# Attention on exactly 64 keys a chunk: units of 128 queries and 8 heads, many small matmuls in three bursts a tile

### Which function is being tuned?

```python
# attention: chunks of 32 queries; keys are 8 memory keys and the tokens from 16 before to 8 behind the chunk
for c in range(S // 32):
    keys = concat(mem_k, k[max(0, 32*c - 16) : min(S, 32*c + 40)])
    vals = concat(mem_v, v[max(0, 32*c - 16) : min(S, 32*c + 40)])
    s = (q[32*c : 32*c + 32] @ keys.T) / sqrt(64)
    a = exp(s - max(s)); a = a / (sum(a) + 1e-9)
    out[32*c : 32*c + 32] = a @ vals
x = out with its 8 heads side by side                       # (4, 768, 512)
# gated layer
gate = sigmoid(causal convolution of x over 5 tokens, channel by channel)
y = ((gate * (x @ w_val)) @ w_out)                          # 512 to 512 to 512
# feed-forward layer
n = (y - mean) / sqrt(var + 1e-6) * g_ln
result = y + relu(n @ w_ch1) @ w_ch2                        # 512 to 2048 to 512
```

### What was edited?

A unit is now 128 queries (4 chunks) and all 8 heads, so a tile has 3 units. Each chunk's scores are a matmul of their own, 64 rows by 32 columns of the array, against exactly 64 keys: 32 for a unit. Keys and values are laid out on the host by pairs of chunks (96 keys a pair), and `pv` takes 16 matmuls, one for each pair and head. Keys outside the sequence are masked by a VectorE memset of the scores in the first and last unit of a sequence. A main tile has three bursts, at steps 0, 5 and 10, each `pv` of one unit and `qk` of the next; attention is 5 units (1 2/3 tiles) ahead. The first convolution tap moves to ScalarE, the convolution is done in two parts, normalized rows share memory with the gate, and 12 of 24 weight pieces are split during main tile 0. The loop over tiles is unrolled in the program.

The core of the diff, with added and kept lines only; what they replace is in the functions above.

```diff
+CPU = P // CHUNK
+UNITS = NT * SUB
+WIN = LEFT + CHUNK + RIGHT + NMEM
+PAIR = LEFT + 2 * CHUNK + RIGHT + NMEM
+HH = H // 2
+assert WIN == 2 * CHUNK and PAIR == 3 * CHUNK and TILE == SUB * P
+
+
+EARLY = 3 * KB
+PIECES = 2 * KB + NB
+RING = 4
+STAGE = RING + SUB
+
+
+BURST = {0: 0, 5: 1, 10: 2}
+INV_AT = {1: 0, 6: 1, 11: 2}
+PT_AT = {2: 0, 7: 1, 12: 2}
+CONV_A = {1: [0], 3: [1, 2], 4: [3]}
+CONV_B = {5: [0, 1], 6: [2, 3]}
+SIGMOID = {6: [0, 1], 7: [2, 3]}
+VAL_AT = {6: 0, 7: 1, 8: 2, 9: 3}
+Y_AT = {11: 0, 12: 1, 13: 2}
+MOMENTS = {12: 0, 13: 1, 14: 2}
+NORM_AT = {13: [0], 14: [1, 2]}
+COLS = [slice(0, 2 * P), slice(2 * P, TILE)]
...
+        qs = [sb(f"q_{r}", [P, HH, P]) for r in range(2)]
+        ks = [sb(f"k_{r}", [P, HH, 2 * PAIR]) for r in range(2)]
+        vs = [sb(f"v_{r}", [PAIR, 2, H, D]) for r in range(2)]
+        probs = [sb(f"probs_{r}", [P, H, WIN]) for r in range(2)]
+        probs_t = sb("probs_t", [PAIR, 2, H, 2 * CHUNK])
...
+        def scores_of(U):
+
+            return z if U in (1, 3) else scores
...
+            load_qk(0)
+            load_qk(1)
+            load_v(0)
+            sp.dma_start(conv[:], conv_t).then_inc(conv_here, 16)
+            sp.dma_start(g_ln[:], g_t).then_inc(gain_here, 16)
+            for n in range(KB):
+                load_piece(n)
+            load_qk(2)
+            load_v(1)
+            sp.dma_start(ident[:], ident_in).then_inc(ident_here, 16)
+            for n in range(KB, STAGE):
+                load_piece(n)
+            load_v(2)
+            load_qk(3)
+            for n in range(STAGE, EARLY):
+                load_piece(n)
+            load_v(3)
+            load_qk(4)
+            load_v(4)
+            load_qk(5)
+            for J in range(RING - 1):
+                load_w2(J)
+            for n in range(EARLY, EARLY + SUB):
+                load_piece(n)
+            for t in range(NT):
                 for s in range(NB):
+                    load_w2(NB * t + s + RING - 1)
+                    if t == 0 and EARLY + SUB + s < PIECES:
+                        load_piece(EARLY + SUB + s)
+                    if s - 1 in BURST:
+                        U = SUB * (t + 1) + 1 + BURST[s - 1]
+                        load_v(U + 2)
+                        load_qk(U + 3)
+                    if s == 0 and t == 0:
+                        load_v(5)
+                        load_qk(6)
+                    elif s == 0:
+                        store(t - 1)
+            store(NT - 1)
+            sp.wait_ge(y_out[0], 16 * SUB * NT // 2)
+            sp.wait_ge(y_out[1], 16 * SUB * NT // 2)
 
...
+            def qk(U):
+                if U >= UNITS:
+                    return
+                pe.wait_ge(qk_in[U % 2], 32 * (U // 2 + 1))
+                wait(pe, exp_done, U - 1 if U < 5 else U)
+                for hh in range(HH):
+                    for c in range(CPU):
+                        for half in range(2):
+                            rows, keys = slice(half * D, (half + 1) * D), c // 2 * PAIR + c % 2 * CHUNK
+                            last = pe.matmul(
+                                scores_of(U)[c * CHUNK:(c + 1) * CHUNK, half, hh * WIN:(hh + 1) * WIN],
+                                qs[U % 2][rows, hh, c * CHUNK:(c + 1) * CHUNK], ks[U % 2][rows, hh, keys:keys + WIN],
+                                start=True, stop=True)
                 last.then_inc(qk_done, 1)
 
+            def pv(U):
+                if U >= UNITS:
+                    return
+                n, g = divmod(U, SUB)
+                pe.wait_ge(v_in[U % 2], 16 * (U // 2 + 1))
                 pe.wait_ge(pt_done, U + 1)
                 wait(pe, xraw_done, U)
+                if g == 0 and n > 0:
+                    pe.wait_ge(h_done, KB * n if n > 1 else 1)
+                for cp in range(2):
+                    for h in range(H):
+                        part, col = D * (h % 2), P * (h // 2) + 2 * CHUNK * cp
+                        last = pe.matmul(m1[part:part + D, col:col + 2 * CHUNK], vs[U % 2][:, cp, h, :],
+                                         probs_t[:, cp, h, :], start=True, stop=True)
                 last.then_inc(pv_done, 1)
 
...
+            qk(0)
+            qk(1)
+            qk(2)
+            pv(0)
+            pv(1)
+            pv(2)
+            for j in range(KB):
+                val(0, j)
+            qk(3)
+            for s in range(SUB):
+                project(0, s)
+            pv(3)
+            qk(4)
+            for s in range(SUB):
+                transpose_xn(0, s)
+            for t in range(NT):
+                n = t + 1
                 for s in range(NB):
+                    up(t, s)
+                    if s in BURST:
+                        pv(SUB * n + 1 + BURST[s])
+                        qk(SUB * n + 2 + BURST[s])
+                    if n < NT:
+                        if s in VAL_AT:
+                            val(n, VAL_AT[s])
+                        if s in Y_AT:
+                            project(n, Y_AT[s])
+                        if s == NB - 1:
+                            for sub in range(SUB):
+                                transpose_xn(n, sub)
+                    if s > 0:
+                        down(t, s - 1)
+                down(t, NB - 1)
 
...
+            def exps(U):
+                if U >= UNITS:
+                    return
                 act.wait_ge(neg_done, U + 1)
                 wait(act, pt_done, U - 1)
+                for h in range(H):
+                    last = act.activation(probs[U % 2][:, h, :],
+                                          scores_of(U)[:, h // HH, h % HH * WIN:(h % HH + 1) * WIN], ACT.Exp,
+                                          bias=neg_max[:, U % 2, h:h + 1], scale=SCALE,
+                                          accum_out=row_sum[:, U % 2, h:h + 1])
                 last.then_inc(exp_done, 1)
 
...
+            def first_tap(n, part):
+                act.wait_ge(xraw_done, SUB * n + 2 + part)
+                if part == 0:
+                    act.wait_ge(halo_done, n + 1)
+                    wait(act, xt_done, SUB * n)
+                    if n == 0:
+                        act.wait_ge(conv_here, 16)
+                for j in range(KB):
+                    last = act.activation(gate(j, COLS[part]), x_raw[:, j, COLS[part]], ACT.Copy, scale=conv[:, j, 0:1])
...
+            exps(0)
+            exps(1)
+            split_hi(0)
+            split_hi(1)
+            exps(2)
+            split_hi(2)
+            split_hi(3)
+            round_x(0)
+            round_x(1)
+            first_tap(0, 0)
+            round_x(2)
+            first_tap(0, 1)
+            for n in range(KB, STAGE):
+                split_hi(n)
+            for j in range(KB):
+                gate_sigmoid(0, j)
+            for j in range(KB):
+                round_h(0, j)
+            for n in range(STAGE, 2 * KB):
+                split_hi(n)
+            exps(3)
+            for n in range(2 * KB, EARLY):
+                split_hi(n)
+            for s in range(SUB):
+                y_to_sbuf(0, s)
+            round_x(3)
+            exps(4)
+            for s in range(SUB):
+                round_xt(0, s)
+            for t in range(NT):
+                n = t + 1
                 for s in range(NB):
+                    relu_hi(t, s)
+                    split_w2_hi(NB * t + s)
+                    if t == 0 and EARLY + s < PIECES:
+                        split_hi(EARLY + s)
+                    if s in BURST:
+                        round_x(SUB * n + 1 + BURST[s])
+                        exps(SUB * n + 2 + BURST[s])
+                    if n == NT:
+                        continue
+                    if s == 0 or s == 5:
+                        first_tap(n, 0 if s == 0 else 1)
+                    for j in SIGMOID.get(s, ()):
+                        gate_sigmoid(n, j)
+                    if s in VAL_AT:
+                        round_h(n, VAL_AT[s])
+                    if s in Y_AT:
+                        y_to_sbuf(n, Y_AT[s])
+                    if s == NB - 1:
                         for sub in range(SUB):
+                            round_xt(n, sub)
 
...
+            def transpose_probs(U):
+                if U >= UNITS:
+                    return
                 dve.wait_ge(norm_done, U + 1)
+                wait(dve, pv_done, U)
+                if U == 0:
+                    dve.wait_ge(zero_done, 1)
+                for c in range(CPU):
+                    pair, odd = divmod(c, 2)
+                    for b in range(2):
+                        row, col = CHUNK * (odd + b), CHUNK * odd
+                        last = dve.transpose(probs_t[row:row + CHUNK, pair, :, col:col + CHUNK],
+                                             probs[U % 2][c * CHUNK:(c + 1) * CHUNK, :, b * CHUNK:(b + 1) * CHUNK])
                 last.then_inc(pt_done, 1)
 
...
+            halo(0)
+            maxes(0)
+            maxes(1)
+            inverses(0)
```

(281 more changed lines are left out.)

489 lines of the change are left out of this document (168 added, 321 removed).

### Where does the old version spend its time?

One profiled execution on the slowest core, in us unless ns is written; L12 is line 12 of the kernel. 1 busy time (PEld: TensorE's weight loads), 2 busy tenths in 40 slices (PEclk: granted clock), 3 DMA queues, 4 the chain that ended last, 5 costly groups with the idle time before them and its releaser, 6 DMA issues.

```text
span 843.7 us, 14202 instructions
## 1 busy us (share of the span) xinstructions
PE 810.9 (96%) x4544; PEld 716.4 (85%) x4544; DVE 502.6 (60%) x1227; ACT 335.6 (40%) x976; POOL 320.1 (38%) x316
## 2 busy tenths in 40 slices
PE   5698799999999999999999999999999999999997
PEld 5586698889988898889988889889988899898996
DVE  4988836793668826795478935688277951122111
ACT  4856544423443254434444335432444342222221
POOL 1425344343434244352444434342443523232332
PEclk9997999999999999999999999999999999999999
DMA  7653032124221143113321242221431131113221
GB/s 208 207 147 92 24 91 79 51 63 139 84 61 57 52 143 108 40 50 118 103 73 47 63 141 79 66 57 60 141 100 39 52 100 38 51 51 101 62 63 38
DMA packets 45442, 70.41 MB, mean 83 GB/s; under 512 B 6258, under 2 KB 18686, under 8 KB 45364
## 3 DMA queue, kind: packets, MB, share of 16 engines
q1 hardware_dynamic: 45340, 69.42, 27.6%
q10 hardware_dynamic: 24, 0.02, 0.0%
HBM read 63.12 MB, written 6.29 MB: 82 GB/s over the span
## 4 chain that ended last, share of the span: by engine, by line
PE 89%; DVE 5%; issue 2%; SPq 1%; ACT 1%; DMA 1%; POOL 0%; POOLq 0%; DVEq 0%; ACTq 0%
PE acc L296 11%; PE z L296 11%; PE z L297 11%; PE z L298 11%; PE acc L298 11%; PE acc L297 10%; PE m L296 5%; PE scores L310 5%; PE m L298 5%; PE m L297 5%; PE side L334 3%; DVE w_lo L565 1%; DVE gate L623 1%; DMA k<-in_k_t 1%; DVE row_max L572 0%
## 5 line engine op out<-in xcount | busy, mean ns | idle before, releaser
L715 POOL TENSOR_TENSOR w<-w_raw,w 128x512 fp32r<-128x512 f32 x128 | 166.4, 1300 | 238.0 <-ACT w L461 238.0
L296 PE MATMUL z<-xt_hi,w_hi 128*128 128x384 f32 x512 | 178.0, 348 | 3.5 <-issue 1.9
L298 PE MATMUL z<-xt_hi,w_lo 128*128 128x384 f32 x512 | 173.5, 339 | 0.0
L297 PE MATMUL z<-xt_lo,w_hi 128*128 128x384 f32 x512 | 173.4, 339 | 0.0
L661 DVE SCALAR_TENSOR_TENSOR hid_lo<-z,hid_hi 128x384 fp32r<-128x384 f32 x128 | 71.2, 556 | 158.2 <-ACT hid_hi L517 158.0
L722 POOL TENSOR_TENSOR probs<-probs,row_inv 96x512 f32<-96x512 f32 x64 | 66.5, 1039 | 252.7 <-DVE row_inv L583 252.7
L296 PE MATMUL acc<-w,hid_hi 128*128 128x512 f32 x384 | 155.5, 405 | 0.9 <-POOL w L715 0.5
L298 PE MATMUL acc<-w,hid_lo 128*128 128x512 f32 x384 | 152.3, 396 | 0.0
L297 PE MATMUL acc<-w,hid_hi 128*128 128x512 f32 x384 | 151.1, 394 | 0.0
L517 ACT ACTIVATE hid_hi<-z 128x384 fp32r<-128x384 f32 x128 | 62.5, 488 | 219.3 <-PE z L298 219.3
L469 ACT ACTIVATE probs<-scores,neg_max 96x128 f32<-96x128 f32 x224 | 78.5, 357 | 118.6 <-DVE neg_max L574 118.5
(11 more groups left out here) (96 smaller groups left out, 1073.5 us busy)
## 6 DMA issues: line engine op xcount, KB each, us to landing
w_raw<-in_w SPq DMA_DIRECT2D x136, 256.0 KB, 2.6
k<-in_k_t SPq DMA_DIRECT2D x64, 128.0 KB, 2.9
v<-in_v_w SPq DMA_DIRECT2D x64, 128.0 KB, 2.5
q<-in_q_t SPq DMA_DIRECT2D x64, 96.0 KB, 2.8
out_y<-y SPq DMA_DIRECT2D x24, 256.0 KB, 2.1
y<-in_w SPq DMA_DIRECT2D x8, 256.0 KB, 3.7
y<-in_w_val SPq DMA_DIRECT2D x3, 256.0 KB, 2.9
w_raw<-in_w_out SPq DMA_DIRECT2D x3, 256.0 KB, 5.3
```

What stands on the lines that cost most here:

```text
L296: pe.matmul(dst, sh, mh, start=first, stop=False)
L297: pe.matmul(dst, sh, ml, start=False, stop=False)
L298: return pe.matmul(dst, sl, mh, start=False, stop=last)
L715: pool.tensor_tensor(w2[j % 2][:, 1, :], w2_raw[j % RING][:], w2[j % 2][:, 0, :].bitcast(F32), ALU.subtract).then_inc(w2_lo_done, 1)
```

### How fast was the old version?

| what | value |
|---|---|
| time, median of three runs | 848.94 us |
| span of the profiled execution | 843.7 us |
| TensorE (PE) busy | 810.9 us, 96% |
| VectorE (DVE) busy | 502.6 us, 60% |
| ScalarE (ACT) busy | 335.6 us, 40% |
| GpSimd (POOL) busy | 320.1 us, 38% |
| share of TensorE in the chain that ended last | 89% |
| exponential of one head, L469 (96x128) | 357 ns each |
| 32x32 transposes, L593 (32x128) | 302 ns each, 48 a tile |
| moved by DMA | 70.41 MB |

### What happened to the run time?

The edit cost 1.3% of the run time.

The changed kernel takes 858.85 us (median of four runs, 857.64 to 860.05), the kernel before on the same chip 849.22 us. The ratio is 1.0127, 95% interval 1.0102 to 1.0152: slower by 1.3%. The forecast was 834 us.

What follows compares the result with a forecast made beforehand. TensorE was taken to bound the kernel wherever main tiles run. 849 less 20 at the start, less 6 over six main tiles, plus 5 in the seventh, plus about 6 for first-tile waits: 834 us, range 812 to 862.

Steps and rivals of the forecast that it cites:

- The term that failed: In a main tile, eight exponentials, some 2.5 us of ScalarE, precede the next hidden-block rounding: about 1.5 us of waiting.
- The matmuls: Main-tile attention on TensorE: 30 ns a score record, 45 ns a value record, 10 us; changes save about 2 us.
- The rival named in the prediction: Small matmuls do not overlap, 60 ns a record, and stall bursts: tile 104 us, kernel 872 us; chance slower 0.20.
- The start: Ahead of the first main tile: 95.1 us falls to an estimated 75 us, a gain of 20 us.
- The first and the seventh main tile: First: about 6 us of waits for late weight pieces; seventh: attention moved into it costs 5 us.

### Why was the prediction wrong: waiting in a main tile was priced at a sixth?

**The main cause.** The change makes each tile's attention cheaper on TensorE and then loses more to waiting than it saved. The largest wait is for one PSUM bank: the next value block of the gated layer can't start until VectorE has multiplied the block before it by its gate. The change moved the convolution that makes the gate into the same tile, right ahead of that multiply, and queued taps of other blocks before it. TensorE idles 29.1 us there over seven tiles, and behind that gap in the third main tile its granted clock falls from 1.00 to 0.52 for 3.5 us, close to the lower of its two levels (1.2 instead of 2.4 GHz). With a second bank for those blocks, and nothing else altered, the kernel took 825.72 us, 0.9753 (0.9716 to 0.9790) of the kernel before, where the changed kernel took 1.0127 (1.0102 to 1.0152).

**The term that failed.** The prediction priced the waiting in a main tile at 1.5 us: eight exponentials in ScalarE's queue ahead of the next rounding. (At the 357 ns that it names eight make 2.9 us, not 2.5; in the changed kernel they take 2.3 us, so that is not where it failed.) In the third main tile it was 6.2 us of idle TensorE and another 3.4 us lost at a lowered clock, 9.6 us. Of the idle time 2.0 us is about what was foreseen: the low part of a weight comes late because ScalarE makes exponentials, and first taps too, before it rounds that weight; 4.2 us is the gate, which the prediction didn't see although the new order of VectorE's queue, the single bank and the convolution next to the value blocks all stand in the diff. So that wait was put at nothing, without a reason. The prediction looked at VectorE only ahead of the first main tile and for the late weight pieces in it, and VectorE's busy share gave no warning (60% before, 53% after). What counted most was the order of the queue: with the multiply moved ahead of the taps and transposes of its step, and nothing else altered, the wait for the gate fell from 29.1 to 10.5 us and the kernel took 829.28 us, 0.9789 (0.9751 to 0.9828) of before.

**The matmuls.** Right in direction, wrong in size. They were put at 10 us a tile plus changes; three bursts hold TensorE 6.3 us, against 12.9 us for attention before. 64 score records start within 0.79 us, 12 ns apart, though each lasts over 200 ns in the trace, so they overlap far more than the prediction assumed with 30 ns a record. The value records are 34 ns apart, where it had 45. The Trainium skill, TensorEngine Tiling (Array Packing), Key Properties, says that different tiles of the array can load and multiply in parallel; this trace agrees, with those 12 ns. The Trainium skill, TensorE: Matmul & The Clock Gate, Back-to-back issue gap, puts a floor of about 25 ns under the distance of small matmuls; the score records here start at half of that. But a matmul of the program shows as two records, and 32 of them in 0.79 us are 24.7 ns apart, so no run here shows that floor to be wrong.

**The rival named in the prediction.** It expected that the small matmuls would not overlap, 60 ns a record and 872 us. Its side, slower, was right and its reason wrong, so that was luck. With the second bank, and with the first convolution tap on ScalarE one step later, every burst is still in place; yet the granted clock is 1.00 from the second main tile on, a tile takes 93.1 to 93.8 us instead of 98.2 before, and the kernel 816.70 us (0.9651, 0.9614 to 0.9688).

**The start.** Right: 20 us were forecast, and the first main tile begins 21.5 us sooner (73.6 us instead of 95.1).

**The first and the seventh main tile.** Undersized. The first was forecast 5 us longer (6 us of waits for late weight pieces, less 1 us gained) and got 11.9 us longer. TensorE's waits in it add up to 11.8 us: 6.1 for the gate, 2.4 for the low part of a weight of the second product, 2.1 for a late weight piece, 1.2 without a wait that the trace names. The foreseen wait lay hidden behind the gate: with the second bank and the later first tap the tile still takes 104.8 us, at a granted clock of 0.92, and there TensorE waits 8.4 us for weight pieces that VectorE splits. No run moved these pieces, so what they cost in time isn't measured. The seventh was forecast 5 us longer and got 8.0, of which 3.9 us are waits (2.0 for the weight, 1.0 for the gate, 0.9 for the low part of x).

**The sum with measured terms.** -21.5 at the start, +11.9 in tile 0, +13.8 in tiles 1 to 5, +8.0 in tile 6, 0 behind: +12.2 us, the difference of the two profiled spans. In tiles 1 to 5 that is 6.6 us a tile gained in matmuls and 9.4 us lost to waits and clock. With the bursts at their measured price and no waits a tile would take 91.6 us, an estimate from the 85.3 us of a tile without attention and three bursts of 2.1 us; the 93.1 to 93.8 us of the run above come near it.

**A wait removed early comes back later.** With only the first tap moved one step later, the wait for the weight fell from 15.0 to 4.4 us, but the gate wait grew from 29.1 to 32.5 us and the kernel took 855.25 us, 1.0093 (1.0064 to 1.0123) of before, which can't be told from the changed kernel's 1.0127 (1.0102 to 1.0152). On top of the second bank the same move was worth 9 us (825.72 to 816.70 us).

### What carries over to other kernels?

When a change moves work of another engine next to a matmul that shares its bank, follow that engine's queue from the instruction that frees the bank backwards, instruction by instruction; its busy share tells nothing about that. A producer that frees a bank belongs ahead of work that nobody waits for yet, or the bank should be doubled with one that is idle at that time. Of several waits in a row, take away the last one first: a gain ahead of it is given back there.

### What did the runs show of the hardware?

The clock doesn't follow the idle time simply. Behind a wait of 2.0 us it fell to 0.50 from 298.8 to 302.1 us in the third tile of the changed kernel (a mean of 0.67 over 5.2 us), while the third tile of the kernel with the reordered multiply had waits of 2.0 and 2.3 us and kept 1.00. In the seventh tile of the changed kernel waits of 2.0, 1.0 and 0.9 us left it at 1.00 as well. What decides was not tested.

Negating the row maxima, 8 numbers in each of 128 partitions, took a median of 1,048 ns and 171 ns at the least; before, with 4 numbers in 96 partitions, the median was 167 ns. The timeline of VectorE and then that of GpSimd in the kernel after show why it stretches:

```profile
351.95 1.25 DVE L573 TENSOR_SCALAR neg_max<-row_max 128x8 f32<-128x8 f32 x1
391.05 1.25 DVE L573 TENSOR_SCALAR neg_max<-row_max 128x8 f32<-128x8 f32 x1
```

```profile
351.88 1.29 POOL L773 TENSOR_TENSOR x_lo<-x_raw,x_hi 128x512 fp32r<-128x512 f32 x1 [0.16 <-ACT x_hi L450]
390.98 1.29 POOL L773 TENSOR_TENSOR x_lo<-x_raw,x_hi 128x512 fp32r<-128x512 f32 x1 [0.16 <-ACT x_hi L450]
```

Both times it ends within 0.04 us of a GpSimd subtraction that began just before it. The same holds for all 15 of the 24 negations that took over 1 us; the eight that took 171 or 172 ns had no GpSimd instruction running when they started, so it isn't their size. The Trainium skill, SBUF — State Buffer, SBUF: two separate sides, says that GpSimd and a VectorE instruction in a two-port mode share a pair of ports as an exclusive lock: the one that starts first holds it for its whole instruction, and the other waits. The rows agree with such a wait; that the negation runs in a two-port mode no row shows. The 0.9 us stand in the chain to the gate, but no run took them out.
